# Attention and two feed-forward networks in one kernel: loads in another order, router logits in quarters of the array

**Profile.** The page is one execution under the profiler, slowest core; times in us unless marked ns, Lnnn a source line. Parts: engine busy times, 40 slices in busy tenths (PEclk is TensorE's granted clock), DMA queues, the critical chain, the costliest instruction groups (busy, mean ns, idle before and its releaser), DMA issues. The chain is left out here.

```text
span 2046.0 us, 29802 instructions
## 1 busy us (share of the span) xinstructions
PE 2019.0 (99%) x10611; PEld 1829.4 (89%) x10611; DVE 1433.8 (70%) x2462; ACT 901.9 (44%) x1659; POOL 1162.7 (57%) x1519
## 2 busy tenths in 40 slices
PE   7999999999999999999999999999999999999999
PEld 6888999999999999999999998999999999998998
DVE  5775877766667676666666778776666666778876
ACT  5763333333333333333333577443333333377775
POOL 3455656455556575555555567666545555657663
PEclk9998999999999999999999999999999999999999
DMA  7631122222112222211222222322212221222221
GB/s 140 128 64 62 62 62 83 62 71 75 62 62 81 64 62 62 83 62 62 73 72 63 64 71 64 102 62 76 70 62 73 72 62 65 80 63 63 93 72 53
DMA packets 159299, 147.69 MB, mean 72 GB/s; under 512 B 64432, under 2 KB 126128, under 8 KB 159152
## 3 DMA queue, kind: packets, MB, share of 16 engines
q1 hardware_dynamic: 159152, 145.79, 24.5%
HBM read 141.05 MB, written 4.72 MB: 71 GB/s over the span
## 5 line engine op out<-in xcount | busy, mean ns | idle before, releaser
L508 POOL TENSOR_TENSOR w_lo<-w_raw,w_hi 128x256 fp32r<-128x256 f32 x480 | 354.2, 767 | 747.0 <-ACT w_hi L857 747.0
L1126 DVE SCALAR_TENSOR_TENSOR acc<-psum,prob_eps,acc 128x512 f32<-128x512 f32 x516 | 387.1, 751 | 273.8 <-PE psum L732 273.1
L732 PE MATMUL psum<-w_hi,h_lo 128*128 128x512 f32 x1440 | 563.8, 392 | 0.0
L730 PE MATMUL psum<-w_hi,h_hi 128*128 128x512 f32 x1440 | 562.1, 390 | 0.6 <-issue 0.6
L731 PE MATMUL psum<-w_lo,h_hi 128*128 128x512 f32 x1440 | 561.1, 390 | 0.0
L671 PE MATMUL psum<-x_hi_a,w_hi 128*128 128x384 f32 x1296 | 438.1, 338 | 4.5 <-DVE c L1093 3.7
L674 PE MATMUL psum<-x_hi_a,w_lo 128*128 128x384 f32 x1296 | 438.7, 338 | 0.0
L673 PE MATMUL psum<-x_lo_a,w_hi 128*128 128x384 f32 x1296 | 437.0, 337 | 0.0
L501 POOL TENSOR_TENSOR w_lo<-s_tmp,w_hi 128x256 fp32r<-128x256 f32 x480 | 356.1, 773 | 0.0
L732 PEld LDWEIGHTS psum<-w_hi,h_lo 128*128 128x128 f32 x1440 | 270.5, 188 | 56.2
L730 PEld LDWEIGHTS psum<-w_hi,h_hi 128*128 128x128 f32 x1440 | 270.3, 188 | 42.8 <-issue 0.9
(11 more groups left out here) (118 smaller groups left out, 2752.2 us busy)
## 6 DMA issues: line engine op xcount, KB each, us to landing
w_raw<-in_moe_w_dram SPq DMA_DIRECT2D x192, 512.0 KB, 3.6
w_raw<-in_moe_w_in_dram SPq DMA_DIRECT2D x24, 512.0 KB, 3.4
w_raw<-in_moe_w_out_dram SPq DMA_DIRECT2D x24, 512.0 KB, 3.7
v_l<-in_v_dram SPq DMA_DIRECT2D x24, 128.0 KB, 3.5
out_dram<-acc SPq DMA_DIRECT2D x2, 1536.0 KB, 6.7
raw_l_q<-in_q_dram SPq DMA_DIRECT2D x8, 288.0 KB, 4.9
raw_l_k<-in_k_dram SPq DMA_DIRECT2D x8, 288.0 KB, 5.6
raw_s_q<-in_q_dram SPq DMA_DIRECT2D x16, 144.0 KB
```

What stands on the lines that cost most here:

```text
L508: pool.tensor_tensor(w2_lo[n % 2][piece], w2_raw[piece], w2_hi[n % 2][piece].bitcast(f32), ALU.subtract).then_inc(w2_lo_s, 1)
L730: pe.matmul(dst, h_hi[:, i, kk, js], w2_hi[s][:, i, :], start=(i == 0), stop=False)
L732: mm = pe.matmul(dst, h_lo[:, i, kk, js], w2_hi[s][:, i, :], start=False, stop=(i == 1))
L1126: ins = dve.scalar_tensor_tensor(a, y, 1.0 if bare else gate_of(n, j), a, ALU.mult, ALU.add)
```

**Starting point.**

| what | value |
|---|---|
| median of three runs | 2040.68 us |
| the profiled execution's own time | 2047.78 us |
| its span | 2046.0 us |
| TensorE (PE) busy | 2019.0 us, 99% |
| PE weight loads busy | 1829.4 us, 89% |
| VectorE, ScalarE, GpSimd busy | 1433.8, 901.9, 1162.7 us |
| granted TensorE clock, mean | 0.993 |
| granted clock, 100 to 120 us | 0.91 |
| PE's waits for `v_s` loads, 0 to 260 us | 3.6 us, 2 waits, the longest 2.5 |
| PE's first wait for `raw_l_q` | 7.0 us |
| logits' matmul records (L646) | 144, PE busy 19.9 us |

**Reference program.**

```python
def attn(q, k, v):            # 4 batches, 8 heads, 576 tokens, 64 wide
    scores = q @ k.T / 8      # heads 0-3: the last 32 tokens; heads 4-7: tokens of the same residue mod 32
    scores = where(mask, scores, -1e9)
    return softmax(scores) @ v

def moe(x, w_gate, w1, w2):   # 2304 tokens, 512 wide, 8 experts, 1024 hidden
    logits = x @ w_gate       # (2304, 8)
    P = exp(logits - logits.max())
    for _ in range(8):        # Sinkhorn
        P /= P.sum(1, keepdims=True) + 1e-9
        P /= P.sum(0, keepdims=True) + 1e-9
        P *= N / E
    return sum(P[:, e:e+1] * (relu(x @ w1[e]) @ w2[e]) for e in range(E))

def moe2(x, w_in, w_out):     # 2048 hidden
    return elu(x @ w_in) @ w_out

out = moe2(moe(attn(q, k, v)))
```

**Change tried.** The loads of a batch are issued in another order, q and k of the strided heads apart, and each group's v has its own semaphore, on which `context` waits group by group. The logits are made with the gate (padded with zeros to 32 columns) as the stationary operand and 128 tokens of `xT` moving: four tiles at a time, tile `j` of a round in columns 32j to 32j+31 of the array. A copy and one matmul with chosen columns of the identity per round turn them back to tokens on partitions. Three rounds are made during attention, two after the first unit's `p7`; the maximum follows `p3`. ScalarE, VectorE and GpSimd change their order of work around the first unit.

```diff
-            def load_v_strided(b):
+            def load_v_strided(b, t):
...
-                            .then_inc(v_in[1], 16)
+                        .then_inc(v_in[L_TILES + t], 16)
...
             for b in range(B):
-                load_qk(b, 1)
-                load_v_local(b)
                 if b + 1 < B:
-                    load_qk(b + 1, 0)
-                load_v_strided(b)
+                    load_qk_local(b + 1)
+                load_v_strided(b, 0)
+                load_v_strided(b, 1)
                 if b == 0:
...
+                for n in range(2):
+                    load_v_strided(b, 2 + n)
+                    if b + 1 < B:
+                        load_qk_strided(b + 1, n)
+                load_v_strided(b, 4)
+                if b + 1 < B:
+                    load_v_local(b + 1)
...
             def context(b, g):
-                per_b = 16 * (L_TILES if kind == 0 else S_TILES * NH)
-                if g == 0 or g == L_TILES:
-                    pe.wait_ge(v_in[kind], b * per_b + per_b)
+                pe.wait_ge(v_in[g], 16 * (1, NH)[kind] * (b + 1))
...
-            def logit(tt, batch):
-                pe.wait_ge(x_done, GROUPS * (batch + 1))
-                for c in range(DC):
-                    mm = pe.matmul(bank(AUX)[:, tt * E:(tt + 1) * E], xT[:, c, tt * P:(tt + 1) * P],
-                                   gate_raw[:, c, :], start=(c == 0), stop=(c == DC - 1))
-                mm.then_inc(logit_ps, 1)
+            def logit_round(r):
+                pe.wait_ge(x_done, GROUPS * -(-(4 * r + round_tiles(r)) * P // S))
+                dst, _ = logit_views(r)
+                for c in range(DC):
+                    for j in range(round_tiles(r)):
+                        t0 = (4 * r + j) * P
+                        mm = pe.matmul(dst[j * QUARTER:(j + 1) * QUARTER, :], gate_pad[:, c, :], xT[:, c, t0:t0 + P],
+                                       start=(c == 0), stop=(c == DC - 1))
+                mm.then_inc(logit_t, 1)
+
+            def select_logits(r):
+                pe.wait_ge(logit_copied, ROUNDS if r in LOGIT_LATE else r + 1)
+                n = round_tiles(r)
+                chosen = ident[0:QUARTER * n, 0:QUARTER * n].rearrange("p (j e) -> p j e", j=n)[:, :, 0:E]
+                pe.matmul(bank(AUX)[:, 4 * r * E:(4 * r + n) * E].rearrange("p (j e) -> p j e", e=E), logit_views(r)[1],
+                          chosen, start=True, stop=True).then_inc(logit_ps, 1)
...
-            for tt in LOGIT_LATE:
-                logit(tt, B - 1)
             p2(0)
+            p7(0)
+            for r in LOGIT_LATE:
+                logit_round(r)
+            p4(0)
+            for r in LOGIT_LATE:
+                select_logits(r)
+            p3(0)
             top_to_row()
-            p7(0)
-            p4(0)
-            top_to_all()
-            p3(0)
...
                     p1(n)
+                    if u == 0:
+                        top_to_all()
                     p6(n)
                     p5(n)
```

More of the change, by code:

```diff
@@ L63, in build @@
     HT = GT // 2
+    QUARTER = P // 4
+    ROUNDS = -(-TT // 4)
     UF = 256
@@ L125, in build @@
         w1_lo = [sb("w1_lo0", [P, 7, 2, P], f32r)]
-        gate_raw = sb("gate_raw", [P, DC, E], f32)
+        gate_pad = sb("gate_pad", [P, DC, QUARTER], f32)
+        logits_t = sb("logits_t", [P, 2, P], f32)
         ident = sb("ident", [P, P], f32)
@@ L155, in build @@
             exp_inv = sb("exp_inv", [P, GROUPS, NH], f32, att)
-        sb("place_w1", [P, 8], f32)
+        sb("place_w1", [P, 40], f32)
         x_hi_b = sb("x_hi_b", [P, XSLOTS - XKEEP, 2, HTOK], f32r)
@@ L203, in build @@
         qk_in = [[sem(f"{n}_in_{kind}") for n in "qk"] for kind in "ls"]
-        v_in = [sem(f"v_in_{n}") for n in "ls"]
+        v_in = [sem(f"v_in_{g}") for g in range(GROUPS)]
         gate_in = sem("gate_in")
@@ L223, in build @@
         x_done = sem("x_done")
+        gate_zeros = sem("gate_zeros")
+        logit_t = sem("logit_t")
+        logit_copied = sem("logit_copied")
         logit_ps = sem("logit_ps")
@@ L296, in build, with round_tiles, logit_views @@
         W0_HI_A, W0_HI_S, W0_LO_A = (3, 3), (3, 9), (3, 8)
[L297 to L304, removed]
+        LOGIT_AT = {(1, 4): 0, (2, 4): 1, (3, 4): 2}
+        SELECT_AT = {(1, 5): 0, (2, 5): 1, (3, 5): 2}
+        LOGIT_LATE = range(len(LOGIT_AT), ROUNDS)
+        def round_tiles(r):
+            return min(4, TT - 4 * r)
+        def logit_views(r):
+            rows = QUARTER * round_tiles(r)
+            late = r - LOGIT_LATE[0] if r in LOGIT_LATE else 0
+            return bank(AUX)[0:rows, (2 + late) * P:(3 + late) * P], logits_t[0:rows, late, :]
         def x_splits(n):
@@ L366, in load_w2, with load_qk_local, load_qk_strided @@
                 sp.dma_start(w2_raw[:, :, :], src).then_inc(w2_in, 16)
-            def load_qk(b, kind):
-                wait(sp, filled, (b - 1) * (2 * FILLS) + FILLS * (kind + 1) if b else 0)
-                raw, run = ((raw_l, L_RUN), (raw_s, S_RUN))[kind]
+            def load_qk_local(b):
+                wait(sp, filled, (b - 1) * (2 * FILLS) + FILLS if b else 0)
                 for n, src in enumerate((q, k)):
[L372 to L383, removed]
+                    tokens = src.rearrange("b h (f p j) d -> f p j b h d", f=2, j=L_RUN // 2)
+                    for f in range(2):
+                        sp.dma_start(raw_l[n][:, f * (L_RUN // 2):(f + 1) * (L_RUN // 2), :]
+                                     .rearrange("p j (h d) -> p j h d", h=NH),
+                                     tokens[f, :, :, b, 0:NH, :]).then_inc(qk_in[0][n], 16)
+            def load_qk_strided(b, n):
+                wait(sp, filled, (b - 1) * (2 * FILLS) + FILLS + FILLS // 2 * (n + 1) if b else 0)
+                tokens = (q, k)[n].rearrange("b h (p j) d -> p j b h d", j=S_RUN)
+                for h in range(NH):
+                    sp.dma_start(raw_s[n][:, :, h * D:(h + 1) * D],
+                                 tokens[:, :, b, NH + h, :]).then_inc(qk_in[1][n], 16)
             def load_v_local(b):
@@ L389, in load_v_local @@
                     s0 = max(0, t * L_ROWS - STRIDE)
-                    sp.dma_start(v_l[:, t, :, 0:D], view[s0:s0 + P, b, 0:NH, :]).then_inc(v_in[0], 16)
-            def load_v_strided(b):
+                    sp.dma_start(v_l[:, t, :, 0:D], view[s0:s0 + P, b, 0:NH, :]).then_inc(v_in[t], 16)
+            def load_v_strided(b, t):
                 view = v.rearrange("b h (m r) d -> r m b h d", r=STRIDE)
[L394 to L399, removed]
-                            .then_inc(v_in[1], 16)
+                wait(sp, ctxed, (b - 1) * GROUPS + L_TILES + t + 1 if b else 0)
+                n_res = rows_of(L_TILES + t) // PER_RES
+                for h in range(NH):
+                    sp.dma_start(v_s[0:n_res * PER_RES, t, h, 0:D],
+                                 view[t * RES_TILE:t * RES_TILE + n_res, :, b, NH + h, :])\
+                        .then_inc(v_in[L_TILES + t], 16)
@@ L402, in _ @@
             sp.dma_start(ident[:, :], eye.ap()).then_inc(ident_in, 16)
-            load_qk(0, 0)
+            load_qk_local(0)
             sp.dma_start(masks[:, :, :], hidden.ap()).then_inc(masks_in, 16)
+            load_qk_strided(0, 0)
+            load_qk_strided(0, 1)
+            load_v_local(0)
             for b in range(B):
-                load_qk(b, 1)
-                load_v_local(b)
                 if b + 1 < B:
-                    load_qk(b + 1, 0)
-                load_v_strided(b)
+                    load_qk_local(b + 1)
+                load_v_strided(b, 0)
+                load_v_strided(b, 1)
@@ L412, in _ @@
                 if b == 0:
-                    sp.dma_start(gate_raw[:, :, :], w_gate.rearrange("(c p) e -> p c e", p=P)).then_inc(gate_in, 16)
+                    sp.wait_ge(gate_zeros, 1)
+                    sp.dma_start(gate_pad[:, :, 0:E], w_gate.rearrange("(c p) e -> p c e", p=P)).then_inc(gate_in, 16)
+                for n in range(2):
[3 more added lines that the diff above has]
+                load_v_strided(b, 4)
@@ L440, in _ @@
             pool.memset(ones[:, :], 1.0).then_inc(ones_made, 1)
+            pool.memset(gate_pad[:, :, :], 0.0).then_inc(gate_zeros, 1)
             pool.memset(prob_eps[:, 0:TT, E:E + 1], EPS).then_inc(eps_made, 1)
@@ L462, in make_t @@
                     if p == 0:
-                        pool.wait_ge(logit_ps, GT)
+                        pool.wait_ge(logit_t, -(-GT // 4))
                     pool.wait_ge(t_made, base + 1)
@@ L524, in _ @@
                     make_s(n)
+                if v_ == 0:
+                    split_s_lo(n)
                 if v_ < U:
                     split_w2_lo(v_)
-                if n < U:
+                if 0 < v_ and n < U:
                     split_s_lo(n)
@@ L757, in _ @@
                     fill(*f)
-                if (b, g) == (1, 5):
+                if (b, g) == (1, 4):
                     pe.wait_ge(gate_in, 16)
```

(39 more changed lines are left out.)

**Effect.** The edit hardly moved the run time (-0.32%).

| | before | after |
|---|---|---|
| median of 12 runs | 2040.74 us | 2035.15 us |
| lowest and highest | 2036.92 to 2046.19 | 2032.62 to 2035.83 |
| ratio, with its 95% interval | | 0.9968 [0.9960, 0.9977] |
| the profiled execution's own time | 2047.78 | 2035.72 |
| its span | 2046.0 | 2033.9 |

The kernel is faster by 5.6 us, a third of the 17 forecast, and lies above the forecast range (2016 to 2034).

The account below looks back on a forecast made before the run. The prediction took TensorE to bound the kernel throughout, with the change acting in its first 180 us. Loads 5, logits during attention 5 and the stretch after attention 7 summed to 17 us: 2024 us, between 2016 and 2034.

Parts of the forecast that it names:

- The loads give 5 us.: Strided v loads, mainly first batch: a semaphore per group returns about 5 us of TensorE's waits and lowered clock.
- Three rounds of logits during attention give 5 us.: Logits during attention: 13 tiles costing 10.9 us become three rounds costing about 4; 6 us less, 5 counted.
- The stretch behind attention gives 7 of its 20.9 us.: Late logits to first down product: 20.9 us become 10.5 at full clock; 7 of the 10 us counted.
- The quarters may run one after another.: Logits' rounds, strongest way to slower: serial quarters with drains, 36 us in place of 18, about 2054 us; slower 0.03.
- serial quarters without drains: Logits' rounds, milder case: the array's quarters run one after another but without drains, giving about 2031 us.
- The maximum's chain fits beside the products.: After attention: the maximum's chain runs beside the products, so it takes none of the gain back.

**Why the prediction was too high by 11 us.**

The change gave 5.6 us where 17 were forecast. **The main cause of what was measured: SyncE, which issues the loads one by one, has a cycle of 32 us for a batch of attention, and the change leaves that cycle as it was.** TensorE's batch fell from 32.5 us to 30.3 where nothing held it up (measured with most of the strided v's transfers left out), so it used up the lead of the loads and then waited for them: 3.1 us at 111 to 114 us, with the clock at 0.68 in the 10 us around and behind it. With six issues of each later batch moved from SyncE to ScalarE, and nothing else, the kernel took 2030.79 us in place of 2035.15, and no wait for v was left.

That is 4.4 of the 11 us that the forecast was off. Of the other 7, about 4 are the stretch behind attention, by an estimate worked out below, and 1.3 the loads; the rest is not traced to a term.

Point by point:

- **"The loads give 5 us."** About right, a little high: the new order of loads alone gave 3.7 us (2037.45 against 2041.16 us of the kernel before in the same runs). The semaphore per group takes away the wait of 2.46 us in the first batch, and the clock of 0.91 in that window became 1.00.
- **"Three rounds of logits during attention give 5 us."** This step failed. The price of a round was right (though 10.9 less 4 is 6.9, and the text says 6): a round takes 1.0 us from start to start (55.79 to 56.80), for four tiles of 0.84 each, and a batch with a round is 2.1 us shorter when SyncE is out of the way. With most of the strided v's transfers left out of both kernels, the changed one leaves attention 6.1 us earlier (146.17 against 152.27), 5 of them gained behind the first batch's scores: there the term comes out as counted. But TensorE's busy time was taken as the time of the path. SyncE's own time did not enter the sum; its timeline shows issues end to end, 31.7 us for the batch at 84 to 116 us, less than a microsecond under TensorE's own 32.5. With the logits changed and the loads left alone, the kernel did not get faster (2041.31 us, ratio 1.0003 [0.9993, 1.0012]): the waits for v went from 3.6 to 7.8 us. The last batch's round gave nothing by the last scores even so (31.1 us, against 30.9 with the old logits); VectorE is busy for 9.6 of 10 us at 120 to 130 us there, and TensorE waits for it 1.3 us in the batch, but that this is the whole cause is not shown.
- **"The stretch behind attention gives 7 of its 20.9 us."** Its mechanism held, its size was taken from an execution that isn't the usual one. In the profiles the stretch went from 20.93 to 10.78 us, and all four kernels with the new order show 10.78 or 10.79. But two other kernels with the old order took 16.7 and 15.0 us with the same instructions, as the clock was at its lower level for a shorter time: the mean clock over the stretch was 0.59, 0.80 and 0.89. The windows of the kernel before, of the one with the loads changed alone, and of the one before with most of the strided v's transfers left out, each by itself:

```profile
155.30:176.20 20.90, 20.16 (x85) 19.03 (x86) 7.74 (x17) 6.89 (x13) 8.35 (x12) 0.59 0.15 51
```

```profile
151.30:168.00 16.70, 15.95 (x86) 15.21 (x87) 7.67 (x17) 6.70 (x13) 8.36 (x12) 0.80 0.19 64
```

```profile
152.30:167.30 15.00, 14.26 (x85) 13.46 (x86) 7.64 (x17) 6.63 (x13) 8.37 (x12) 0.89 0.21 71
```

  Against those two the new order saves 4 to 6 us, not 10. The profiled execution of before had a mean clock of 0.993 over the whole span; 33 later runs of the same kernel had 0.996 to 0.999. 0.004 of 2046 us is 8 us, about what that execution lay above the median. The prediction took its prices from this execution and subtracted them from the median.

  How much is left in a usual run can be estimated. In all seven profiles the time behind the first down product is the same, 1869.8 to 1871.3 us. If what a profiled execution lies above its kernel's median lies in this stretch, a usual run spends 13.9 us in it in the kernel before (20.9 less 7.0), 13.1 with the loads changed alone (16.7 less 3.6) and 14.1 with the transfers left out (15.0 less 0.9): the new order then saves about 3 us, and not 7.
- **"The quarters may run one after another."** They did not: 32 records of a round took 1.01 us from start to start, 0.03 us each, where a record of the old form took 0.105 us and one of 128 columns by itself was estimated at 0.14. The Trainium skill (TensorEngine Tiling (Array Packing), Key Properties) has tiles that load and multiply in parallel; these records agree. The clock stayed at 1.00 through the new stretch. (The 2031 us given for serial quarters without drains do not follow from the text's own prices: 144 records at 0.14 us are 20 us where the sum has 5, which would make about 2039.)
- **"The maximum's chain fits beside the products."** It did: TensorE is busy from 152.81 us to the first down product without a wait, after one of 0.85 us for ScalarE's copy ahead of `p2`, and up to 260 us it never waits for the maximum.

How the 5.6 us divide between the parts can't be read from one pair of profiles. Without the new loads the logits give nothing, with them about 2 us (2037.45 to 2035.15), and with most of the strided v's transfers left out 8.3 us (2038.37 to 2030.04). Left open is what makes one issue of 31.5 KB, 126 rows of 256 bytes, take SyncE about 0.75 us, more than one of 128 KB of the local v (0.51 us). That the kernel with the new logits and the old loads was not faster at all fits an estimate: its profiled execution left attention 1.5 us later than the kernel before's and was itself 2.0 us below its median, which together take back the 3 us of the last stretch; longer waits and a third fall of the clock in attention are what its one profile shows for it.

**What to carry to other kernels.**

An engine that only issues transfers can be the limit while it counts as idle: before pricing a gain in a loop at the compute engine's busy time, add up the issue times per round on the issuing engine and compare the two cycles. Take prices and the base from the same kind of run: where the profiled execution is several microseconds above the median and its clock below that of the other runs, the part of a stretch that is lost clock must not be counted as a sure gain. And when two engines are within 3% of one another, as 31.7 and 32.5 us a batch here, what a change in the one gives depends on the other: the logits gave nothing with the old loads, about 2 us with the new ones and 8 with most of the strided v's transfers left out.

**What the runs showed of the hardware.**

- A load issued by SyncE during attention occupied it for 0.35 to 2.2 us in the changed kernel (for the strided v 0.75 us in the median, at 31.5 KB mostly); the issues of the local v, 128 KB each, took 0.375 us on ScalarE and 0.51 on SyncE, both in the median.
- A plain 32-bit matmul with 8 moving columns took 0.105 us from record to record, with loads of 128 by 128 weights that took 0.19 us each and overlapped. With a stationary of 128 by 32 a load took 0.11 us, and four of these at different columns of the array with 128 moving columns went through in about the time estimated for one, 32 records in 1.01 us:

```profile
L674 PEld LDWEIGHTS psum<-xT,gate_pad x144: 106/110/110, 55.8 to 156.7; 128*32 128x32 f32 x144
L674 PE MATMUL psum<-xT,gate_pad x144: 272/273/298, 55.8 to 156.8; 128*32 128x128 f32 x144
```

- A wait cost more than its length here. After the 3.09 us at 111 to 114 us the clock was granted at the lower of its two levels, 0.50 (1.2 GHz), in the next window; in the kernel with the six issues on ScalarE the same batch ran at 1.00 and took 31.1 us in place of 36.3:

```profile
112.00:114.00 2.00, 0.00 (x0) 0.00 (x0) 0.68 (x1) 0.00 (x0) 1.24 (x2) 0.88 0.27 59
114.00:118.00 4.00, 3.85 (x22) 3.42 (x23) 0.75 (x3) 2.11 (x5) 0.48 (x1) 0.50 0.89 193
```

  The Trainium skill (TensorE: Matmul & The Clock Gate, The HAM clock gate) describes a gate that passes either all pulses or half of them; the trace agrees, with 0.50 behind the gap and 1.00 at 90 to 112 us; a window with a value between them, as the 0.88, is a mean in which the level changed.
- How long the old late logits and what follows them ran at the lower level differed between executions of the same instructions (mean clocks of 0.59, 0.80 and 0.89). The three kernels with the old late logits spread over 7 to 9 us, as the kernel before from 2036.92 to 2046.19; the four with the new ones over 2 to 4, as the changed one from 2032.62 to 2035.83. That fits this stretch as the cause of the spread, which was not measured run by run.
